# Expert tiles' x gathered in quarter rows and turned by VectorE's 32x32 blocks

### What is the reference?

```python
xn = x / (norm(x) + 1e-6);  en = expert_emb / (norm(expert_emb) + 1e-6)
logits = xn @ en.T / tau
expert_idx = argmax(logits, axis=1)
gate_w = softmax(logits)[arange(N), expert_idx]
for e in range(E):                       # E = 8
    mask = expert_idx == e
    h = maximum(x[mask] @ w1[e], 0.0)    # 512 -> 1024
    out[mask] = gate_w[mask, None] * (h @ w2[e])   # 1024 -> 512
```

### What does the change do?

x2 is stored to HBM with its columns interleaved (column `k*128+p` at place `4*p+k`), and so are the unit embeddings that it is multiplied with. For every planned tile but the first, the gather of 128 whole rows (2 KB each) becomes four gathers of 128 quarter rows (512 B each): gather c takes, for partition 32a+b, quarter a of the row of token 32c+b. After that one VectorE transpose of 32x32 blocks over the 128x512 tile gives x transposed, in SBUF. The quarter ids (4*id + a) are made once, by a ScalarE copy that spreads the table, four small PE transposes and a VectorE multiply-add. PE turns x only for the first planned tile and the star tile, there with strided reads. VectorE's transpose stands in its step behind the low part of the hidden values and ahead of the low parts of the weights; it waits for the tile's gather.

```diff
@@ gather (GpSimd)
                 hold(pool, ids_taken, s + 1)
-                hold(pool, xg_transposed, s - 1)
-                pool.indirect_dma_start(out=xg[buf % 2][:], out_offset=None, in_=x2_dram,
-                                        in_offset=bass.IndirectOffsetOnAxis(ap=ids[buf][:, 0:1], axis=0)).then_inc(gathered[buf % 2], 16)
+                if isinstance(s, int) and s == 0:
+                    pool.indirect_dma_start(out=xg[0][:], out_offset=None, in_=x2_dram,
+                                            in_offset=bass.IndirectOffsetOnAxis(ap=ids[0][:, 0:1], axis=0)).then_inc(gathered[0], 16)
+                    return
+                if isinstance(s, int) and s == 2:
+                    pool.wait_ge(xg_transposed, 1)
+                hold(pool, xg_turned, s - 2)
+                for c in range(4):
+                    pool.indirect_dma_start(out=xg[buf % 2][:, c * P:(c + 1) * P], out_offset=None, in_=x2_dram.rearrange("t (a d) -> (t a) d", a=4),
+                                            in_offset=bass.IndirectOffsetOnAxis(ap=ids[buf][:, c + 1:c + 2], axis=0)).then_inc(gathered[buf % 2], 16)
@@ copies of x2 (ScalarE; VectorE's alike)
-                    act.copy(x2[:, st, :], acc[st]).then_inc(acc_copied, 1)
+                    act.copy(stored(x2[:, st, :]), acc[st].rearrange("t (k p) -> t k p", k=KC)).then_inc(acc_copied, 1)
@@ high_xg (ScalarE; low_xg on VectorE reads the same source)
-                act.wait_ge(xg_transposed, s + 1)
+                first = isinstance(s, int) and s == 0
+                if first:
+                    act.wait_ge(xg_transposed, 1)
+                else:
+                    act.wait_ge(xg_turned, s)
                 wait(act, hid_ready, s - 1)
-                act.copy(xgh[buf % 2][:], psXG.rearrange("p (k t) -> p k t", k=KC)).then_inc(xg_high, 1)
+                act.copy(xgh[buf % 2][:], (psXG if first else xT[:]).rearrange("p (k t) -> p k t", k=KC)).then_inc(xg_high, 1)
@@ once, ahead of the expert tiles (ScalarE)
+            act.wait_ge(tabs_loaded, 16)
+            act.copy(spread.rearrange("n c (a t) -> n c a t", a=4),
+                     tabs[:, 0:2 * P:2].rearrange("n (c t) -> n c t", c=4).unsqueeze(2).broadcast_to((NTILE, 4, 4, 32))).then_inc(tabs_spread, 1)
             act.wait_ge(planned, 1)
@@ VectorE
+            def turn_xg(r, i, ahead):
+
+                at = tile(r, i, ahead)
+                if at is None:
+                    return
+                s, buf = at
+                nth = 2 * r + (i + ahead) // 2 if not isinstance(s, int) else s // 2
+                dve.wait_ge(gathered[buf % 2], 64 * nth + (64 if buf % 2 else 16))
+                dve.wait_ge(xg_split, s)
+                dve.transpose(xT[:].rearrange("p (k c t) -> p k c t", k=KC, c=4),
+                              xg[buf % 2][:].rearrange("p (c d k) -> p k c d", c=4, k=KC)).then_inc(xg_turned, 1)
 
             take_ids(0, 0, 0)
+            dve.wait_ge(spread_transposed, 1)
+            dve.tensor_scalar(ids_all[:, :, 1:5].rearrange("p s c -> p c s"), quarter_ids, 4.0, quarter[:, 0:1], ALU.mult, ALU.add).then_inc(ids_ready, 1)
+            dve.wait_ge(ids_ready, 2)
             take_ids(0, 0, 1)
@@ VectorE's step
                 low_hT(r, i)
+                turn_xg(r, i, 1)
                 low_w(r, i, 0, w2raw, w2h4, w2l4, w2_high, w2_split)
@@ TensorE
             pe.wait_ge(w1_high, KC)
             warm(9)
+            pe.wait_ge(tabs_spread, 1)
+            for c in range(4):
+                last = pe.transpose(quarter_ids[:, c, :], spread[:, c, :], ident[0:NTILE, 0:NTILE])
+            last.then_inc(spread_transposed, 1)
             pe.wait_ge(planned, 1)
@@ TensorE's step
                 first_expert_product(r, i)
-                transpose_xg(r, i, 1)
                 second_expert_product(r, i)
                 transpose_hid(r, i)
```

More of the change, by code:

```diff
@@ L107, in build @@
         prow = sb("prow", [P, 1])
+        quarter = sb("quarter", [P, 1])
         FAR = 2 * ROWS // P
@@ L204, in build @@
         tabs = sb("tabs", [NTILE, 2 * P], scope=phase2)
-        ids_all = sb("ids_all", [P, NTILE], I32, phase2)
         gates_all = sb("gates_all", [P, NTILE], scope=phase2)
-        ids = [sb(f"ids{i}", [P, 1], I32, phase2) for i in range(4)]
         gate = [sb(f"gate{i}", [P, 1], scope=phase2) for i in range(4)]
@@ L218, in build @@
         star_y = sb("star_y", [P, DM], scope=phase2)
+        xT = sb("xT", [P, KC * P], scope=phase2)
+        spread = xT[0:NTILE, :].rearrange("n (c p) -> n c p", c=4)
+        ids_all = sb("ids_all", [P, NTILE, 5], scope=phase2)
+        ids = [sb(f"ids{i}", [P, 5], I32, phase2) for i in range(4)]
         mstep, dstep = sem("mstep"), sem("dstep")
@@ L247, in build @@
         totals_ready, planned = sem("totals_ready"), sem("planned")
+        tabs_spread, spread_transposed = sem("tabs_spread"), sem("spread_transposed")
         rows_planned, tabs_loaded, tabs_transposed, ids_ready, ids_taken = (sem(n) for n in (
@@ L252, in build @@
         w1_high, w2_high, w1_split, w2_split = sem("w1_high"), sem("w2_high"), sem("w1_split"), sem("w2_split")
-        xg_transposed, xg_high, xg_split = sem("xg_transposed"), sem("xg_high"), sem("xg_split")
+        xg_transposed, xg_turned, xg_high, xg_split = sem("xg_transposed"), sem("xg_turned"), sem("xg_high"), sem("xg_split")
         hid_ready, relued, hid_transposed, hT_high, hT_split = (sem(n) for n in (
@@ L267, in build, with stored @@
         star_y_copied, star_y_stored = sem("star_y_copied"), sem("star_y_stored")
+        def stored(ap):
+            return ap.rearrange("t (p k) -> t k p", k=KC)
         def grouped(bank):
@@ L298, in build @@
         psXG = banks[:, 5, :]
+        quarter_ids = banks[:, 6, 0:4 * NTILE].rearrange("p (c s) -> p c s", c=4)
         q_blocks, k_blocks = (x.rearrange("b h (i p) d -> p (b h i) d", p=WINDOW) for x in (q, k))
@@ L603, in constants @@
                     alone(pool.memset(changes[:, 0:1], 0.0))
+                    for a in range(4):
+                        alone(pool.memset(quarter[32 * a:32 * a + 32, :], float(a)))
                     pool.sem_inc(consts_made, 1)
@@ L1015, in scale_emb @@
                 then(dve.reciprocal(en1[:, 2:3], en1[:, 1:2]))
-                then(dve.tensor_scalar(embn[:], embs[:], en1[:, 2:3], None, ALU.mult))
+                then(dve.tensor_scalar(stored(embn[:]), embs[:].rearrange("e (k p) -> e k p", k=KC), en1[:, 2:3], None, ALU.mult))
                 dve.sem_inc(en_scaled, 1)
@@ L1039, in copy_acc @@
                     dve.wait_ge(en_stored, 16)
-                dve.tensor_copy(x2[:, 2, :], acc[2]).then_inc(acc_copied, 1)
+                dve.tensor_copy(stored(x2[:, 2, :]), acc[2].rearrange("t (k p) -> t k p", k=KC)).then_inc(acc_copied, 1)
             def dot(m, e, st):
@@ L1229, in _ @@
             dve.wait_ge(tabs_transposed, 1)
-            dve.tensor_copy(ids_all[:], banks[:, 7, 0:NTILE])
+            dve.tensor_copy(ids_all[:, :, 0], banks[:, 7, 0:NTILE])
             dve.tensor_copy(gates_all[:], banks[:, 7, P:P + NTILE]).then_inc(ids_ready, 1)
@@ L1242, in take_ids @@
                 dve.tensor_copy(gate[buf][:], gates_all[:, ds(s, 1)])
-                dve.tensor_copy(ids[buf][:], ids_all[:, ds(s, 1)]).then_inc(ids_taken, 1)
+                of = slice(0, 1) if isinstance(s, int) and s == 0 else slice(0, 5)
+                dve.tensor_copy(ids[buf][:, of], ids_all[:, ds(s, 1), of].rearrange("p s c -> p (s c)")).then_inc(ids_taken, 1)
             changes_and_slots = {}
@@ L1286, in low_xg @@
                 s, buf = at
+                turned = psXG if isinstance(s, int) and s == 0 else xT[:]
                 dve.wait_ge(xg_high, s + 1)
-                dve.tensor_tensor(xgl[buf % 2][:], psXG.rearrange("p (k t) -> p k t", k=KC), xgh[buf % 2][:], ALU.subtract).then_inc(xg_split, 1)
+                dve.tensor_tensor(xgl[buf % 2][:], turned.rearrange("p (k t) -> p k t", k=KC), xgh[buf % 2][:], ALU.subtract).then_inc(xg_split, 1)
+            def turn_xg(r, i, ahead):
[8 more added lines that the diff above has]
+                              xg[buf % 2][:].rearrange("p (c d k) -> p k c d", c=4, k=KC)).then_inc(xg_turned, 1)
             take_ids(0, 0, 0)
+            dve.wait_ge(spread_transposed, 1)
+            dve.tensor_scalar(ids_all[:, :, 1:5].rearrange("p s c -> p c s"), quarter_ids, 4.0, quarter[:, 0:1], ALU.mult, ALU.add).then_inc(ids_ready, 1)
+            dve.wait_ge(ids_ready, 2)
             take_ids(0, 0, 1)
@@ L1472, in _ @@
                         for kk in range(KC):
-                            last = pe.transpose(psXG_star[:, kk * P:(kk + 1) * P], xg[1][:, kk * P:(kk + 1) * P], ident[:])
+                            last = pe.transpose(psXG_star[:, kk * P:(kk + 1) * P], stored(xg[1][:])[:, kk], ident[:])
                         last.then_inc(star_x_transposed, 1)
@@ L1549, in slot_and_live, with transpose_xg @@
                 return slots_and_lives[key]
```

(6 more changed lines are left out.)

### What does the profiler show before the change?

The page is one execution under the profiler, slowest core; times in us unless marked ns, Lnnn a source line. Parts: engine busy times, 40 slices in busy tenths (PEclk is TensorE's granted clock), DMA queues, the critical chain, the costliest instruction groups (busy, mean ns, idle before and its releaser), DMA issues. The chain is left out here.

```text
span 831.3 us, 16229 instructions
## 1 busy us (share of the span) xinstructions
PE 799.9 (96%) x4681; PEld 692.4 (83%) x4682; DVE 474.3 (57%) x1419; ACT 368.1 (44%) x906; POOL 201.7 (24%) x275
## 2 busy tenths in 40 slices
PE   7899999999999999999999999889999999999992
PEld 6888888888888888888888988768888888888871
DVE  7666555775577557755773576835553613416522
ACT  4555554434443444344432323525653624435523
POOL 4457521222222212221222011321111111111111
PEclk9999999999999999999999999989999999999996
DMA  9872222342223222322210540144663416144410
GB/s 181 240 242 58 46 64 52 86 91 62 50 84 92 59 52 92 89 64 60 82 55 4 192 138 1 39 143 154 237 243 128 145 47 233 51 157 180 171 45 21
DMA packets 106437, 87.86 MB, mean 106 GB/s; under 512 B 79138, under 2 KB 80290, under 8 KB 106370
## 3 DMA queue, kind: packets, MB, share of 16 engines
q1 hardware_dynamic: 98530, 74.92, 29.9%
q0 software_dynamic: 4608, 11.32, 4.2%
q10 hardware_dynamic: 3232, 0.79, 0.5%
HBM read 148.68 MB, written 11.46 MB: 193 GB/s over the span
## 5 line engine op out<-in xcount | busy, mean ns | idle before, releaser
L1401 PE MATMUL banks<-xh,win_h 128*128 128x384 f32 x384 | 135.5, 353 | 1.5 <-issue 0.8
L1403 PE MATMUL banks<-xh,win_l 128*128 128x384 f32 x384 | 129.0, 336 | 0.0
L1402 PE MATMUL banks<-xl,win_h 128*128 128x384 f32 x384 | 128.7, 335 | 0.0
L1030 DVE TENSOR_TENSOR gl<-gf,gh 128x384 fp32r<-128x384 f32 x96 | 56.2, 585 | 110.7 <-ACT gh L756 110.7
L1403 PE MATMUL banks<-wout_h,gl 128*128 128x512 f32 x288 | 114.0, 396 | 0.0
L1402 PE MATMUL banks<-wout_l,gh 128*128 128x512 f32 x288 | 113.7, 395 | 0.0
L558 POOL TENSOR_TENSOR sm<-sm,rr 128x384 f32<-128x384 f32 x48 | 48.4, 1007 | 267.6 <-DVE rr L955 267.3
L1401 PE MATMUL banks<-wout_h,gh 128*128 128x512 f32 x288 | 112.7, 391 | 0.0
L756 ACT CAST gh<-gf 128x384 fp32r<-128x384 f32 x96 | 49.3, 513 | 140.4 <-PE banks L1403 86.1
L749 ACT ACTIVATE gf<-banks 128x384 f32<-128x384 f32 x96 | 47.2, 491 | 139.0 <-PE banks L1403 136.7
L1271 DVE TENSOR_TENSOR hTl<-banks,hTh 128x512 fp32r<-128x512 f32 x48 | 31.1, 687 | 94.2 <-ACT hTh L879 94.0
(11 more groups left out here) (224 smaller groups left out, 1510.2 us busy)
## 6 DMA issues: line engine op xcount, KB each, us to landing
w1raw<-in_moe_w_dram SPq DMA_DIRECT2D x100, 512.0 KB
w2raw<-in_moe_w_dram SPq DMA_DIRECT2D x100, 512.0 KB
x2T<-unit_embeddings SPq DMA_DIRECT2D x20, 256.0 KB
junk<-unit_embeddings SPq DMA_DIRECT2D x20, 256.0 KB
x_rows<-x SPq DMA_DIRECT2D x6, 768.0 KB, 5.1
wout_raw<-in_moe_w_out_dram SPq DMA_DIRECT2D x4, 1024.0 KB, 7.1
win_raw<-in_moe_w_in_dram SPq DMA_DIRECT2D x3, 1024.0 KB, 10.1
vw<-in_v_dram SPq DMA_DIRECT2D x16, 192.0 KB, 3.0
```

The source lines that it names most:

```text
L1030: dve.tensor_tensor(gl[c % 2][:], gf[c % 2][:], gh[c % 2][:], ALU.subtract).then_inc(g_split, 1)
L1401: pe.matmul(to, sh, mh, start=start, stop=False)
L1402: pe.matmul(to, sh, ml, start=False, stop=False)
L1403: return pe.matmul(to, sl, mh, start=False, stop=stop)
```

### How fast was the old version?

| | before |
|---|---|
| time, median of 3 runs (range) | 834.2 us (833.33 to 834.5) |
| span of the profiled execution | 831.3 us |
| PE busy | 799.9 us (96%) |
| DVE busy | 474.3 us (57%) |
| ACT busy | 368.1 us (44%) |
| POOL busy | 201.7 us (24%) |
| expert tiles, 562 to 778 us: PE busy, of 216.0 us | 216.0 us |
| the same stretch: DVE busy | 96.5 us |
| last 17 us, 814 to 831: PE busy | 3.25 us |

### What was predicted before the run?

TensorE sets the pace, but VectorE's wait for gathers bounds steps with new weights. 834.2 + 12 (8 early steps, 2 start, 2 empty tiles) - 4 where TensorE still sets the pace = 842 us, range 830 to 851.

### Faster or slower?

The kernel now needs 5.1% more time.

The change made the kernel slower: 877.4 us, median of 4 runs (874.08 to 879.57), against 834.2 us (833.33 to 834.5); the ratio is 1.0513, 95% interval 1.0497 to 1.053. The profiled execution has a span of 876.0 us against 831.3 us.

The account below looks back on a forecast made before the run.

Parts of the forecast that it names:

- the circle that it named: VectorE's turn waits for its gather, which waits for ids taken behind the previous turn and the low parts of the weights.
- TensorE gives back 0.44 us a step, 9 us in all: Expert loop: four transposes fewer per step save about 0.44 us, 9 us over some 21 tiles, if nothing else limits.
- A circle of 13.1 to 14.1 us with new weights, 9 us without: Expert loop round on VectorE and GpSimd: 13.1 to 14.1 us in fourteen of twenty steps, about 9 otherwise; TensorE needs 11.8.
- up to tile 7: First six steps with new weights, in a row from 560 us: 8 us lost against before; later losses and gains about equal.
- took off 4 more: Steps of the expert loop where TensorE still sets the pace: 4 us subtracted from the sum.
- Landing: End of a tile's gathers: the last lands 3 to 3.9 us after its issue, 7 to 8 after the first starts.
- The turn: VectorE's transpose of a tile's x: 0.8 us, estimated from 0.68 for a pass over 128x512.
- Ids and handing over: Between the low parts of the weights and the first gather issue: 0.7 us.
- The pitch of issues: Four gather issues on GpSimd follow each other 1.3 us apart (0.96 and 0.30 idle).
- Start 2 us: Before the expert loop: 2 us more, as quarter ids wait for the warming matmuls, then four issues follow.
- Tail 2 us: Empty tiles at the end: 2 us more, their step waiting for the last gather, issued from 808, landed about 815.5.
- The way to the other side, 827 us if the circle stays under 12 us: Quarter gathers land in 2.5 us; the transposes' 9 us come home less 2 at the ends; faster had chance 0.15.

### Why was the prediction wrong?

The forecast was 842 us, in a range of 830 to 851, slower; measured were 877.4 us. The direction held, and so did the circle that it named; the size did not: 8 us of loss were forecast and 43 came. The step that failed is the price of that circle. The forecast sized it at 13.1 to 14.1 us where new weights are split and 9 elsewhere, and then let most of its cost cancel against savings. Measured were 12.9 to 17.8 us (mean 14.7) in the fourteen rounds with new weights and 10.3 to 12.9 in six without, and little cancelled.

**Main cause.** VectorE's turn stands ahead of the weights and of the ids in its line and waits there for a gather that itself waits for ids taken behind the turn before it. Four gather issues, 1.26 us apart, make this circle (turn, low parts of weights, ids, issues, landing) 13 to 18 us long in steps with new weights, against the 11.8 us that TensorE needs. The nineteen rounds from tile 1 to tile 20 took 263.4 us against 224.2 at TensorE's pace. That the circle is the cause is shown, by two runs above all. With all four gathers kept and only the turn moved behind weights and ids, the kernel took 836.2 us, 1.0018 times the time before (1.0003 to 1.0033), in place of 877.4. With the order kept and one gather in place of four it took 828.4 us (one run, its x put together wrongly). Two gathers gave 840.7 us (one run, likewise). Rivals fell with them: VectorE did the same turns and low parts in those runs, so its load is not the cause; and with four gathers but TensorE turning x it took 841.7 us (one run), so gathers, new layout and a longer start come to 8 us together.

**TensorE gives back 0.44 us a step, 9 us in all.** Right: its steps fell from 12.24 to 11.8 us wherever nothing held them. In the change itself that was so in five of the twenty steps.

**A circle of 13.1 to 14.1 us with new weights, 9 us without.** This is the term that was mis-sized, and the sum built on it is the second half of the miss. The twenty steps lost 34.6 us: 19.4 up to tile 7, where the forecast had 8, and 15.2 behind it, where it had about none and then took off 4 more. The forecast's own circle did not allow that: fourteen rounds of 13.1 to 14.1 us are 18 to 32 us over a pace of 11.8, which less 9 saved and with 4 for the two ends gives 847 to 861 us. The quiet steps between have no more than their 0.44 us each to give. The rest of the way to 877 us is in the parts as measured:

- Landing. The forecast gave 3 to 3.9 us everywhere. In quiet stretches it was 2.4 to 2.7 us, but 4.9 to 6.5 us for the gather ahead of each of the seven changes of w1, because the next expert's weights were being fetched then (the DMA engines were busy 0.97 of one such stretch). The kernel before had shown it, landing in up to 6.2 us, and the forecast used the median, 3.9. With a quarter of the weights' bytes the maximum fell to 3.8 us, and the kernel took 856.3 us, 21 less.
- Gaps on VectorE. Between the turn and the low parts of w1 lay up to 2.5 us (11.3 us in seven waits that no other engine ended), between the turn and the ids up to 2.3 us where no weights change. Before, VectorE had such gaps too (7.1 us in nine ahead of the gate and ids), while TensorE had no wait at all from 562 to 778 us; put behind a wait that ends late, they are in the circle. What fills them is not shown. The forecast had none of them, and a round without new weights was 10.3 to 10.4 us, not 9, and 12.3 to 12.9 where its gather landed late.
- The turn: 1.09 us, not 0.8.
- Ids and handing over. From the end of the low parts to the first issue lay 0.4 us in the first rounds and 0.95 in the loop; the forecast had 0.7. The pitch of issues (1.26 us) was as forecast.
- Slow matmuls, which the forecast did not have, are no part of it. After four of its waits TensorE ran its next 24 matmuls in 6.9 to 8.2 us in place of 5.3, 9.0 us in all; in one such stretch the granted clock was 0.50 (the 1.2 GHz level) in the last 3.9 us of standing still and for 6.1 us of matmuls. But every turn had waited last for its gather, so the rounds would have been as long with fast matmuls; TensorE would have waited instead.

**Start 2 us.** TensorE's tile 0 began 2.6 us later, and 2.0 us of it lay far ahead of the quarter ids, in the dense layer, which the forecast did not look at: copies of x2 into interleaved columns take 1.12 us on ScalarE in place of 0.59 and 1.07 us on VectorE in place of 0.69. Their part of the 2.0 us was not measured alone: the stretch ahead of the first copy already differed by 1.0 us, though in the kernel where TensorE turns x, where it differed by 0.1, tile 0 came as late (552.8 us). So the total was near the forecast, but its place was not: behind the dense layer, where the forecast had it, lay 0.6 us.

**Tail 2 us.** It was 7.5 us. The forecast counted one late gather; the three empty tiles too go round the circle (10.4 and 9.0 us between their turns). With one gather the tail is that of before, 39.7 us. With four gathers and no circle it was 3.3 us longer than before (TensorE turning x) and 4.5 (turn moved back), so the circle is only the other 3 to 4 us of the 7.5; what four gathers cost there stays open.

**The way to the other side, 827 us if the circle stays under 12 us.** The condition was that the quarter gathers land in 2.5 us. In quiet rounds they did, in 2.4 to 2.7 us, and rounds with new weights were still 12.9 us or more: four issues 1.26 us apart, the low parts and the turn go past 12 us by the forecast's own terms (0.8 + 4.63 + 0.7 + 3.8 + 2.5 = 12.4). With one gather, a circle of about 12 us, the kernel took 828.4 us; that it is so near 827 is in part luck, as its ends came out otherwise (start 2.3 us longer, tail not at all).

### What carries over to other kernels?

When a wait is put into an engine's line, follow what stands behind it in that line and ask whether it feeds the thing waited for; if so, add up the whole round, issue after issue, and compare it with the step, before any saving is counted. Take the landing time from the stretch where it will matter, with the other transfers that run then, not the median over the kernel. The cure is order: take the addresses for the next tile before waiting for this one; with that alone this change went from 877 to 836 us. That is the time before and no less: the transposes' saving is there in the twenty steps (235.7 us in place of 240.9), and start and tail take it back. No kernel run here computes the right output faster than the one before.

### What did the runs show of the hardware?

A gather issue on GpSimd takes 0.95 to 1.03 us where VectorE runs no subtraction of two SBUF operands beside it, in all eight kernels. Begun while VectorE subtracts two SBUF operands of 128x1024, it takes up to 2.01 us (median 1.70 of 34 issues, with ids taken ahead of the weights) and 1.71 to 1.92 us (four issues, with the turn behind weights and ids). In the change itself no issue began there; the longest, 1.18 us, ran beside a subtraction of two SBUF operands of 128x512. The Trainium skill, GPSIMD Engine Reference, section 8 (Key points), says of GpSimd that it "Shares its SBUF interfaces with VectorE", with contention where a VectorE instruction has two SBUF inputs; these rows agree.

Writing x2 with 16 bytes from element to element takes ScalarE 1.12 us for 128x512 in place of 0.59, nearly twice as long, and VectorE 1.07 us in place of 0.69. The Trainium skill, SBUF — State Buffer, section "Door 1: The DMA port swizzle", states that SBUF has lines of 16 bytes and that "each access that crosses to a new line pays a penalty"; the trace agrees for these writes. The turn reads x at the same distance and took 1.09 us; whether its reads set that was not tried.
